# Three schedule shifts in a fused attention and two-MLP kernel: weight preparation, the first two quads, and a batch's last operands

### What is the reference?

```python
x = attn_out.transpose(0, 2, 1, 3).reshape(4, 576, 512)
# first MLP: layer norm, 512 -> 2048 -> 512, residual
xn = (x - mu) / np.sqrt(var + 1e-06) * g_ln
x = x + np.maximum(xn @ w_ch1, 0.0) @ w_ch2
# second MLP: 512 -> 1024, conv of 3 along the tokens, gate, 1024 -> 512
h = np.maximum(x @ w_in, 0.0)
hp = pad(h, 1)                      # along the tokens
for k in range(3):
    conv_out += conv_w[k] * hp[:, k:k + S, :]
return (h * (1.0 / (1.0 + np.exp(-conv_out)))) @ w_out
```

### What was edited?

1. The scaling, cast and subtraction of weight tiles 5, 6 and 7 come one step earlier.
2. In quads 0 and 1 the four transposes stand after `product_7` and `product_3` of each quad, where before all four stood in quad 1. ScalarE copies two of them in quad 0 and two in quad 1, the VectorE additions that feed them come earlier, and only the cast of quad 1 waits for the stores of the transposed tiles. In quad 2 `product_5` comes ahead of the first tile of `down_c`.
3. Operands 5 and 6 of a batch: ScalarE casts operand 6 in the quad before the batch, VectorE subtracts operand 5 at the end of that quad and operand 6 at the first place of the batch's first quad (before: operand 5 at the first place and operand 6 at the second).

```diff
--- before.py
+++ after.py
@@ -177,7 +177,7 @@
 
 
 
-W_STEP = ([14, 18, 24, 25, 26, 28, 29, 30] + [72 + 2 * j for j in range(8)]
+W_STEP = ([14, 18, 24, 25, 26, 27, 28, 29] + [72 + 2 * j for j in range(8)]
           + [U0 + N1 + 6 + 7 * p for p in range(PAIRS)] + [C0 - 7, C0 - 6, C0 - 4, C0 - 3])
 W_AT = {s: j for j, s in enumerate(W_STEP)}
 
@@ -770,8 +770,11 @@
                 pe.wait_ge(part_ok, 4 * q + 1)
                 product(q, u_ps[0], S3, T3)
 
-            def products_4_3(q):
+            def product_4(q):
+                pe.wait_ge(part_ok, 4 * q + 1)
                 product(q, u_ps[1], A22, T4)
+
+            def product_3(q):
                 pe.wait_ge(part_ok, 4 * q + 2)
                 product(q, u_ps[0], S4, B22)
 
@@ -837,35 +840,42 @@
                 if 0 <= s - 1 - U0 < N1 + N2:
                     down(s - 1 - U0)
             ys = extras(C0)
-            for z in range(QUADS + 2):
+            product_1(0)
+            down(N1 + N2 - 1, (0, 1))
+            products_6_2(0)
+            down(N1 + N2 - 1, (2, 3))
+            product_5(0)
+            product_7(0)
+            extra_transposes(ys[0])
+            product_4(0)
+            product_3(0)
+            extra_transposes(ys[1])
+            product_1(1)
+            products_6_2(1)
+            product_5(1)
+            product_7(1)
+            extra_transposes(ys[2])
+            product_4(1)
+            product_3(1)
+            extra_transposes(ys[3])
+            for z in range(2, QUADS + 2):
                 if z == QUADS + 1:
                     down_globals((0, 1, 2))
                 if z < QUADS:
                     product_1(z)
-                if z == 0:
-                    down(N1 + N2 - 1, (0, 1))
-                if z < QUADS:
                     products_6_2(z)
-                if z == 0:
-                    down(N1 + N2 - 1, (2, 3))
-                if z >= 2:
-                    down_c(z - 2, (0,))
-                if z < QUADS:
+                if z == 2:
                     product_5(z)
-                if z == 1:
-                    extra_transposes(ys[0])
-                    extra_transposes(ys[1])
+                down_c(z - 2, (0,))
+                if 2 < z < QUADS:
+                    product_5(z)
                 if z < QUADS:
                     product_7(z)
-                if z == 1:
-                    extra_transposes(ys[2])
-                    extra_transposes(ys[3])
-                if z >= 2:
-                    down_c(z - 2, (1, 2))
+                down_c(z - 2, (1, 2))
                 if z < QUADS:
-                    products_4_3(z)
-                if z >= 2:
-                    down_c(z - 2, (3,))
+                    product_4(z)
+                    product_3(z)
+                down_c(z - 2, (3,))
             down_globals((3,))
 
         @block.vector
@@ -1134,20 +1144,20 @@
                     prepare[z + 1, 2] = [(y_sum, b, 2)]
                 prepare[z + 2, 0], prepare[z + 2, 1] = [(y_sum, b, 3)], [(x_low, b, 0)]
                 prepare[z + 2, 2], prepare[z + 3, 0] = [(x_low, b, 1)], [(x_low, b, 2)]
-                prepare[z + 3, 1], prepare[z + 3, 2] = [(x_low, b, 3)], [(x_low, b, 4)]
-                prepare[z + 4, 0], prepare[z + 4, 1] = [(x_low, b, 5)], [(x_low, b, 6)]
+                prepare[z + 3, 1], prepare[z + 3, 2] = [(x_low, b, 3)], [(x_low, b, 4), (x_low, b, 5)]
+                prepare[z + 4, 0] = [(x_low, b, 6)]
 
             def prepared(z, n):
                 for step, b, i in prepare.get((z, n), []):
                     step(b, i)
 
             ys = list(range(after_chunk2(len(CH2) - 1), TILES))
+            add_y(ys[0], len(CH2) - 1)
             parts_11_and_u2(0)
-            y_sum(1, 0)
-            add_y(ys[0], len(CH2) - 1)
             add_y(ys[1], len(CH2) - 1)
             part_u3(0)
             parts_22_and_u4(0)
+            y_sum(1, 0)
             parts_12_and_21(0)
             add_y(ys[2], len(CH2) - 1)
             add_y(ys[3], len(CH2) - 1)
@@ -1323,7 +1333,8 @@
                     else:
                         act.wait_ge(dn_ok, DN[N1 + N2])
                         act.wait_ge(t_ok, len(T_SEQ))
-                        y_stored(act, TILES - 1)
+                        if q == 1:
+                            y_stored(act, TILES - 1)
                 nc.scalar.copy(hc[q % 2][:, 1 - i, 0, :], cv[:, 1 - i, :]).then_inc(chi_ok, 1)
 
             def read_y(b, j):
@@ -1382,11 +1393,14 @@
                     p1(z)
                 if 0 < z <= QUADS:
                     relu(z - 1, 1)
-                if z == 1:
-                    for use in ys:
-                        extra_high(use)
+                if z < 2:
+                    extra_high(ys[2 * z])
+                if z == 0:
+                    extra_high(ys[1])
                 if 0 < z <= QUADS:
                     sigmoid(z - 1, 0)
+                if z == 1:
+                    extra_high(ys[3])
                 if z >= 2 and last == 0 and done > 0:
                     read_y(done - 1, 3)
                 if 0 < z <= QUADS:
@@ -1395,10 +1409,8 @@
                 if 0 < z <= QUADS:
                     high_g(z - 1, 1)
                 if r in (2, 3) and b < BATCH:
-                    for i in ((0, 1, 2), (3, 4, 5))[r - 2]:
+                    for i in ((0, 1, 2), (3, 4, 5, 6))[r - 2]:
                         x_high(b, i)
-                if r == 0 and 1 < b <= BATCH:
-                    x_high(b - 1, 6)
                 if z >= 2 and last == PAIRS - 1:
                     for j in range(3):
                         read_y(done, j)
```

### What does the profiler show before the change?

How to read it: one execution, slowest core, us unless ns; L and a number is a source line. 1 busy time by engine, 2 the same in 40 slices (tenths; PEclk the granted TensorE clock), 3 DMA queues, 4 the chain that set the end, 5 groups by cost and what they waited for, 6 DMA issues and landing times.

```text
span 706.2 us, 14744 instructions
## 1 busy us (share of the span) xinstructions
PE 674.0 (95%) x6089; PEld 575.5 (82%) x6090; DVE 336.9 (48%) x882; ACT 283.3 (40%) x572; POOL 107.1 (15%) x98
## 2 busy tenths in 40 slices
PE   8779799999999999999999999999979999898997
PEld 4558588878888888999999988888869889797986
DVE  3675435443543343111312221143378798888872
ACT  5556443434343143221212212124265666575652
POOL 0124400000000024312213040513400000000000
PEclk9899999999999999999999999999999999999999
DMA  9999454646531245216144463504310110210102
GB/s 318 381 366 343 159 212 169 218 139 220 169 135 34 90 137 179 90 66 188 38 122 136 138 168 116 167 17 163 124 60 0 65 60 1 78 46 0 60 1 74
DMA packets 65746, 92.68 MB, mean 131 GB/s; under 512 B 6928, under 2 KB 44048, under 8 KB 65168
## 3 DMA queue, kind: packets, MB, share of 16 engines
q1 hardware_dynamic: 65312, 91.22, 38.4%
q10 hardware_dynamic: 368, 0.52, 0.3%
HBM read 66.57 MB, written 25.17 MB: 130 GB/s over the span
## 4 chain that ended last, share of the span: by engine, by line
PE 75%; DVE 11%; ACT 5%; issue 4%; DMA 2%; POOL 2%; SPq 0%; ACTq 0%
PE u_ps L584 31%; PE y_ps L584 23%; PE s_ps L584 11%; PE t_ps L635 4%; PE o_ps L584 4%; DVE cv L1068 2%; DVE cv L1074 2%; POOL w_lo L1429 2%; DMA two<-in_kq 2%; DVE xc L1019 1%; ACT hc L1327 1%; ACT cv L1311 1%; DVE rows L1050 1%; DVE rows L1038 1%; DVE rows L1058 1%
## 5 line engine op out<-in xcount | busy, mean ns | idle before, releaser
L995 DVE SCALAR_TENSOR_TENSOR hb<-u_ps,hb 128x384 fp32r<-128x384 f32 (+1 forms) x48 | 28.9, 602 | 166.8 <-ACT hb L1267 166.8
L1267 ACT ACTIVATE hb<-u_ps 128x384 fp32r<-128x384 f32 (+1 forms) x48 | 25.3, 527 | 169.7 <-PE u_ps L584 169.7
L584 PE MATMUL u_ps<-xn,w_hi 128*128 128x256 f32 x448 | 85.7, 289 | 5.7 <-POOL w_lo L1429 5.6
L584 PEld LDWEIGHTS u_ps<-xn,w_hi 128*128 128x128 f32 x448 | 70.4, 190 | 9.7 <-POOL w_lo L1429 6.7
L584 PE MATMUL u_ps<-xb,w_hi 128*128 128x384 f32 (+1 forms) x256 | 72.2, 363 | 0.0
L995 DVE SCALAR_TENSOR_TENSOR h_lo<-u_ps,h_hi 128x256 fp32r<-128x256 f32 x56 | 23.8, 424 | 94.9 <-ACT h_hi L1267 94.9
L584 PE MATMUL u_ps<-xc,ws_hi 128*128 128x272 f32 x320 | 62.9, 291 | 5.7 <-DVE xc L1019 5.6
L1429 POOL TENSOR_TENSOR w_lo<-w_raw,w_hi 128x512 fp32r<-128x512 f32 x36 | 47.0, 1327 | 117.9 <-ACT w_hi L1242 85.4
L584 PE MATMUL u_ps<-xn,w_lo 128*128 128x256 f32 x224 | 63.2, 282 | 0.0
L584 PE MATMUL y_ps<-w_hi,hb 128*128 128x512 f32 x192 | 60.8, 397 | 0.0
L1068 DVE SCALAR_TENSOR_TENSOR cv<-rows,conv_sb,cv 128x544 f32<-128x544 f32 x64 | 50.0, 783 | 18.1 <-ACT cv L1311 16.9
(11 more groups left out here) (142 smaller groups left out, 1393.2 us busy)
## 6 DMA issues: line engine op xcount, KB each, us to landing
vv<-in_vx SPq DMA_DIRECT2D x16, 1300.0 KB, 9.2
two<-in_kq SPq DMA_DIRECT2D x15, 704.0 KB, 8.1
w_raw<-in_wall SPq DMA_DIRECT2D x18, 512.0 KB, 4.4
xn_parts<-xn SPq DMA_DIRECT2D x14, 512.0 KB, 4.8
xb<-xn_parts SPq DMA_DIRECT2D x14, 512.0 KB, 7.0
y_first<-y_sb SPq DMA_DIRECT2D x17, 256.0 KB, 4.5
yl<-y_first SPq DMA_DIRECT2D x17, 256.0 KB, 4.0
xr<-x_rows SPq DMA_DIRECT2D x17, 256.0 KB, 3.6
```

Of the source, the lines that this page charges most:

```text
L584: return nc.tensor.matmul(out, lhsT, rhs, start=start, stop=stop)
L995: v.scalar_tensor_tensor(out=lo, in0=u_ps[n % 2][:, 0:width], scalar=0.0, in1=hi.bitcast(f32), op0=ALU.max, op1=ALU.subtract).then_inc(hlo ...
L1267: nc.scalar.activation(h_parts(n)[0], u_ps[n % 2][:, 0:width], ACT.Relu).then_inc(hhi_ok, 1)
```

### How long did it take before?

| | before |
|---|---|
| median of 3 runs | 709.19 us (708.36 to 709.33) |
| profiled execution, own time | 707.97 us |
| its span | 706.2 us |
| busy, share of the span | TensorE 95%, VectorE 48%, ScalarE 40%, GpSimd 15% |
| mean granted TensorE clock | 0.988 |
| chain that ended last, by engine | TensorE 75%, VectorE 11%, ScalarE 5%, issue 4% |

### Faster or slower?

Run time went down by 1.1%.

| | before | after |
|---|---|---|
| median | 709.01 us (4 runs, 708.36 to 709.33) | 700.99 us (4 runs, 700.60 to 702.01) |
| profiled execution, its span | 707.97 us, 706.2 us | 700.6 us, 698.8 us |

The ratio is 0.989, 95% interval 0.9873 to 0.9907: 8.0 us faster. The time was forecast as 700.4 us.

What follows compares the result with a forecast made beforehand. TensorE was taken as nearly always busy, so gains came from its waits: 4.5 + 4.0 + 0.3 = 8.8 us, making 709.2 into 700.4 us, range 697.0 to 706.0.

Steps and rivals of the forecast that it cites:

- Weight tiles 5 to 7: First MLP: scaling, copying and splitting these one step sooner ends TensorE's four waits for low weight halves; 4.5 us gained.
- slow case: Later product 5 copy lengthens idle by 5 us, boundaries gain nothing, first MLP's loads arrive too late: about 711.5 us.
- The batch boundaries: Second MLP, three boundaries: moving one subtraction out of the boundary quad gains 1.35 us each, 4.0 us in all.
- The other subtraction: Second MLP: the subtraction added to the quad before a boundary falls where VectorE waits for ScalarE; no cost counted.
- The start of the second MLP: Where TensorE waits 2.9 us for hc: earlier transposes and a shorter gate chain, less the product 5 copy; 0.3 us gained.
- The forecast's own pieces: Second MLP's start: VectorE and ScalarE gate chain gains about 1 us; product 5's copy ends 0.9 us after hc is ready.
- The low clock after the idle: Start of the second MLP: TensorE's lower clock after its idle stays; no gain counted for it.
- Product 5 ahead of the down projection costs: Start of the second MLP: the first product 5 block needs a copy ending 0.9 us after hc was ready.

### Why was the prediction right in total and wrong in its parts?

The forecast was 8.8 us gained, and 8.0 us were measured. The main cause of the measured gain is the earlier preparation of a batch's last two operands: alone it took the kernel from 709.2 to 701.2 us. Of it, about 6 us are shorter boundaries at full clock and 1.8 us, on average over the traces, are falls of TensorE's clock that no longer happen. That the sum came out right is luck: one term was far too large and the two others too small.

- **Weight tiles 5 to 7, forecast 4.5 us, measured about nothing.** Alone these steps gave a ratio of 0.9996 (0.998 to 1.0013). The step that failed was to count a step's lead as a gain because TensorE "has no listed wait for anything else there": TensorE's waits were read, and what feeds the earlier step was not. Late loads stood in the forecast only as a part of its slow case.

  VectorE runs in a fixed order, so once the scaling of tile 5 was placed one step sooner it stood 4.0 to 6.0 us for that tile's load. In the kernel before the load was issued at 58.56 us and the scaling ran at 67.21 us; in the changed kernel it was issued at 61.01 us and the scaling started at 68.01 us, when the data were there (6.9 us from issue to landing). The attention work behind it on VectorE came late, and TensorE waited up to 2.7 us for the tile x_loc and up to 2.2 us for xn in place of 5.6 us in four waits for the weights.

  With the load left out and the tile made from old data, the early steps were worth 3.9 us (705.6 against 709.4 us), close to the 4.5 us of the forecast. That shows the load to be the cause: earlier weights were worth what the forecast said, and the load took it. In part it did so through TensorE's clock: the stage took 27.6 us in all four traces with the old steps, 27.7 and 28.3 us in two with the early steps in which the granted clock fell to 0.50, and 25.7 us in the trace of the changed kernel, where it did not fall. What the early steps are worth within the changed kernel was not measured apart.
- **The batch boundaries, forecast 4.0 us, measured 6 to 8 us.** That the waits for the last operand would go, and that they were not all to be had at their face value of 5.6 us, was the right kind of reasoning; the size was off twice. First, the step across a boundary fell from 12.30 to 10.41 us, by 1.9 us and not by 1.35 (the last step but one, which is no boundary, fell by 0.5 us too): the forecast took off the excess over an ordinary quad (1.25 us) but put only 0.1 us on the subtraction that leaves VectorE's loop. That subtraction takes 0.72 us, and 12.30 - 1.25 - 0.72 is 10.33 us.

  The forecast gives no reason for so little. A limit could have been TensorE's own work of a quad, 10.79 us in the trace after; but the other quads of a batch take 11.05 us, so the copy can catch up on TensorE in the boundary quad, and the average of a batch (10.9 us), not each quad, has to stay above 10.79. The other subtraction, moved into the quad before, costs next to nothing there, as forecast: that step is 11.08 us and was 11.05.

  Second, the wait at a boundary sometimes dropped TensorE's granted clock to half, which made that quad 1.5 us longer each time. It did so at 6 of 15 boundaries in five traces that still had the wait, and at none of 9 without it; the one trace that the forecast had showed none of it. Mean over the traces, the part with the three boundaries went from 137.6 to 129.8 us.
- **The start of the second MLP, forecast 0.3 us, measured 2.8 us alone (interval 1.7 to 4.0).** The direction of each piece was right. The VectorE and ScalarE chain that restarts TensorE in quad 2 gained 2.2 us and not 1: the product 1 copy of quad 2 comes 21.3 us after that of quad 0, before it was 23.5 us. (The forecast's own pieces, 1 us less 0.9 us, make 0.1 us and not 0.3.) The first three quads took 32.8 us against 34.7 us on average with the old order, 1.9 us; the rest of the 2.8 us lies within the interval. The ScalarE casts that this restart needs no longer wait for the stores of the transposed tiles, and two of the four transposes have left quad 1, which probably helps too; the two were not tried apart. The low clock after the idle stayed in the changed kernel, as forecast, but for 3 us where the trace of before has 6.
- **Product 5 ahead of the down projection costs, forecast 0.9 us.** The changed kernel waits 3.3 us for the copy that product 5 needs. With product 5 put back behind the first tile of the down projection it waits 2.4 us for the down projection's operand and restarts 0.9 us sooner, just as forecast, and the kernel took 698.75 us, the lowest of all. That the move costs time is likely but not shown: the first three quads are 0.6 us shorter without it, but of the two traces only the one with it has the low clock there; the medians differ by 2.2 us, and of the 2.0 us between the two profiled spans 1.3 us arose before the second MLP, where the programs are the same.
- **What stays open.** Alone, the operands gave 8.0 us, the first quads 2.8 us and the weights about nothing; together they gave 8.0 us (interval 6.6 to 9.0), and 10.5 us (8.8 to 12.8) with product 5 put back. The traces of the second MLP alone would give about 9.6 us together (7.8 and 1.8). The profiled execution of the changed kernel reached the second MLP 0.3 to 3.8 us later than those of the seven others, with an unexplained TensorE wait of 3.8 us in the attention part, and still was the fastest of the kernel's four executions (700.60 us). Whether that wait is chance or comes with the change was not tried.
- **The slow case.** Its 711.5 us do not follow from its terms: 5 us lost and nothing gained elsewhere would make 714.2 us.

### What carries over to other kernels?

Before a step is moved earlier on an engine that works in order, look at when its input lands, and at what stands behind it on that engine; a wait that leaves the busiest engine may only have changed its name. A recurring wait on TensorE can cost more than its own length, because the clock may fall after it, so one trace of before can understate what its removal is worth: count it over several. In a loop that two engines share, an operation taken out of one pass can be worth its full length, here 0.72 us, when the other engine has time in hand from the other passes.

### What did the runs show of the hardware?

The same wait did not always bring the clock down. TensorE's waits of 1.5 to 2.1 us at the boundaries were followed by a granted clock of 0.50 in 6 cases and by 1.00 in 9, and waits of 2.05 us are in both groups. After the 2.9 us wait at the restart of quad 2, in the five kernels with the old order of the quads, it was 0.50 in three (the kernel before among them) and 1.00 in two (one of them the kernel with the weight steps alone). The restart of the kernel before, granted clock in the third column from the right:

```profile
527.00:530.00 3.00, 2.82 (x7) 2.24 (x8) 2.92 (x6) 2.89 (x5) 0.72 (x1) 0.50 0.02 5
530.00:533.00 3.00, 3.00 (x14) 2.96 (x13) 2.92 (x6) 1.38 (x3) 0.00 (x0) 0.50 0.00 0
```

The same place in the kernel with the weight steps alone:

```profile
525.00:528.00 3.00, 2.40 (x12) 1.93 (x12) 2.92 (x5) 2.81 (x6) 0.72 (x1) 1.00 0.02 5
528.00:531.00 3.00, 2.74 (x15) 2.39 (x16) 2.96 (x6) 1.51 (x3) 0.00 (x0) 1.00 0.00 0
```

The Trainium skill, "TensorE: Matmul & The Clock Gate", section "What's actually happening", says that the gate is set "based on how busy the PE has been recently" and knows only a half and a full rate. The traces agree on the two rates: every fall went to 0.50 and lasted some microseconds of busy time, and the values between, such as 0.68, are stretches that hold a change.
